# Linear attention, routed experts and a gated product on one core: order of the experts' second product, parts of the last rows' sum, store of the last group, and place of the routing's gathers

## What was changed

- In the experts' second product TensorE finishes the first block of 128 rows before it begins the second, and signals each; `delta` of a block waits for that block alone. At the start of a tile TensorE begins with the first two of three parts of `xg_lo`.
- In the switch to the gated product the high parts of both blocks are added ahead of the low parts. ScalarE casts the first weight block between its two casts of `delta`, and GpSimd's last sums wait for the low parts.
- The last group's output is produced, scaled and stored bank by bank: three stores of 256 KB with a semaphore each in place of one of 768 KB; the last six parts of the product come in another order.
- The load of the first expert's second weights is issued only when the first two row gathers have landed. Half of the comparison `til_oh` stands ahead of the wait for the first table. Two of the fills are shorter, 19 to 14 and 3 to 2.

```diff
@@ -333,6 +333,8 @@
         yf_done = sem("yf_done")
+        part_done = sem("part_done")
+        end_done = [sem(f"end_done{k}") for k in range(KD)]
         oa_done = sem("oa_done")
@@ -410,6 +412,8 @@
             load_w1(0, expert(0))
+            for i in range(SB):
+                sp.wait_ge(xg_in[i], 16)
             with sp.Fori(0, tiles) as t:
@@ -446,8 +450,10 @@
                 store_group(g)
-            store_group(GROUPS - 1)
-            sp.wait_ge(o_out, 16 + 16 * GROUPS)
+            for k in range(KD):
+                sp.wait_ge(end_done[k], 1)
+                sp.dma_start(out[k * P:(k + 1) * P, (GROUPS - 1) * GT:GROUPS * GT], o_sb[:, k, :]).then_inc(o_out, 16)
+            sp.wait_ge(o_out, 16 * GROUPS + 16 * KD)
 
@@ -598,6 +604,7 @@
             pool.sem_inc(turns, 1)
+            pool.wait_ge(dlo_done, SB)
             sums(last)
@@ -752,9 +759,12 @@
             link(nc.vector.reciprocal(gate, gate), gate_done)
+            half = UNITS // 2
+            link(nc.vector.tensor_tensor(til_oh[:, 0:half], down(til_i[:, 0:half], half, COLS), along(iota_p[:, 0:COLS], half, COLS),
+                                         ALU.is_equal))
             dve.wait_ge(tab0_done, 1)
             link(nc.vector.tensor_scalar(idx_first[:], TAB0, float(N), None, ALU.add), tables0)
-            link(nc.vector.tensor_tensor(til_oh, down(til_i, UNITS, COLS), along(iota_p[:, 0:COLS], UNITS, COLS),
+            link(nc.vector.tensor_tensor(til_oh[:, half:], down(til_i[:, half:], half, COLS), along(iota_p[:, 0:COLS], half, COLS),
                                          ALU.is_equal))
@@ -795,10 +805,10 @@
                                             ALU.is_equal).then_inc(group_done, 1)
-                ready(dve, gy_done, t)
                 ready(dve, keep_done, t)
...
                 for i in range(SB):
+                    ready(dve, gy_done, t * SB + i)
                     nc.vector.tensor_scalar(delta[:, i, :], GY[i],
@@ -831,10 +841,13 @@
                                             ALU.subtract).then_inc(glo_done, 1)
-                if ahead:
-                    split_x(g + 1)
+                dve.wait_ge(o_out, g * 16 + 16)
+                if not ahead:
+                    dve.wait_ge(part_done, 4)
+                    nc.vector.tensor_scalar(o_sb[:, 1, :], OP[1], 1.0 / 6.0, None, ALU.mult).then_inc(end_done[1], 1)
+                    return
+                split_x(g + 1)
                 ready(dve, yf_done, g * K2 + (K2 - 1))
-                dve.wait_ge(o_out, g * 16 + 16)
                 nc.vector.tensor_scalar(o_sb[:, 2, :], OP[2], 1.0 / 6.0, None, ALU.mult).then_inc(ov_done, 1)
@@ -929,6 +942,7 @@
             with act.Fori(0, tiles) as t:
+                ready(act, gy_done, t * SB + (-1))
                 act.wait_ge(w2_in_s, t * 16 + 16)
@@ -942,7 +956,6 @@
                 keep(t + 1)
-                ready(act, gy_done, t)
 
@@ -964,10 +977,15 @@
                     nc.scalar.copy(g_hi[:, i, :], g6[i]).then_inc(ghi_done, 1)
-                if ahead:
-                    split_x(g + 1)
+                act.wait_ge(o_out, g * 16 + 16)
+                if not ahead:
+                    act.wait_ge(part_done, 3)
+                    nc.scalar.activation(o_sb[:, 0, :], OP[0], ACT.Copy, scale=1.0 / 6.0).then_inc(end_done[0], 1)
+                    act.wait_ge(part_done, 6)
+                    nc.scalar.activation(o_sb[:, 2, :], OP[2], ACT.Copy, scale=1.0 / 6.0).then_inc(end_done[2], 1)
+                    return
+                split_x(g + 1)
                 ready(act, yf_done, g * K2 + (K2 - 1))
-                act.wait_ge(o_out, g * 16 + 16)
                 for i in (0, 1):
@@ -977,8 +995,9 @@
                 nc.scalar.copy(d_hi[:, i, :], delta[:, i, :]).then_inc(dhi_done, 1)
-            ready(act, w1l_done, tiles * KD + (KD - 1))
-            split_block(0)
+                if i == 0:
+                    ready(act, w1l_done, tiles * KD + (KD - 1))
+                    split_block(0)
             split_x(0, TP_FIRST)
@@ -1099,7 +1118,7 @@
             pe.matmul(RANK, before[:], oneh.rearrange("p e i -> p (e i)"), start=False, stop=True).then_inc(rank_done, 1)
-            fill(19)
+            fill(14)
 
@@ -1117,7 +1136,7 @@
             table(TAB, vals, 0).then_inc(tab_done, 1)
-            fill(3)
+            fill(2)
 
@@ -1142,27 +1161,29 @@
                 ready(pe, w1l_done, t * KD + (KD - 1))
-                ready(pe, xgl_done, t * 2 + 1)
+                ready(pe, xgl_done, t * 2)
                 for f in range(K1):
...
                     for k in range(KD):
+                        if f == 0 and k == 2:
+                            ready(pe, xgl_done, t * 2 + 1)
                         c = slice(f * P, (f + 1) * P)
...
                 transpose_g(t + 1)
-                free(pe, delta_done, t * SB + (SB - 1), SB)
-                for f in range(K1):
-                    if f % HB == 0:
-                        ready(pe, w2l_done, t * QH + f // HB)
-                        ready(pe, hl_done, t * QH + f // HB)
-                    for i in range(SB):
-                        c = slice(i * P, (i + 1) * P)
+                for i in range(SB):
+                    free(pe, delta_done, t * SB + i, SB)
+                    c = slice(i * P, (i + 1) * P)
+                    for f in range(K1):
+                        if i == 0 and f % HB == 0:
+                            ready(pe, w2l_done, t * QH + f // HB)
+                            ready(pe, hl_done, t * QH + f // HB)
                         ins = three_part(GY[i], h_hi[:, f, c], h_lo[:, f, c], w2_hi[:, f, :], w2_lo[:, f, :],
                                          f == 0, f == K1 - 1)
-                ins.then_inc(gy_done, 1)
+                    ins.then_inc(gy_done, 1)
 
@@ -1173,16 +1194,18 @@
 
+            def out_part(g, f, k):
+                c = slice(KD * P + k * P, KD * P + (k + 1) * P)
+                ready(pe, glo_done, g * K2 + f)
+                return three_part(OP[k], wm_hi[:, f, c], wm_lo[:, f, c], g_hi[:, f % 3, :], g_lo[:, f % 3, :],
+                                  f == 0, f == K2 - 1)
+
             def out_block(g, f):
-                i, nf = f % 3, g * K2 + f
-                ready(pe, glo_done, nf)
                 if f == 0:
...
                 for k in range(KD):
-                    c = slice(KD * P + k * P, KD * P + (k + 1) * P)
-                    ins = three_part(OP[k], wm_hi[:, f, c], wm_lo[:, f, c], g_hi[:, i, :], g_lo[:, i, :],
-                                     f == 0, f == K2 - 1)
+                    ins = out_part(g, f, k)
                 ins.then_inc(yf_done, 1)
@@ -1200,10 +1223,13 @@
                         out_block(g, f - 2)
-                out_block(g, K2 - 2)
                 if ahead:
+                    out_block(g, K2 - 2)
                     transpose_group(g + 1)
-                out_block(g, K2 - 1)
+                    out_block(g, K2 - 1)
+                else:
+                    for k, f in ((0, K2 - 2), (1, K2 - 2), (0, K2 - 1), (1, K2 - 1), (2, K2 - 2), (2, K2 - 1)):
+                        out_part(g, f, k).then_inc(part_done, 1)
 
@@ -1212,15 +1238,15 @@
             pe.sem_inc(pe_turns, 1)
-            for i in range(SB):
-                pe.wait_ge(dlo_done, i + 1)
-                for k in range(KD):
-                    c = slice(k * P, (k + 1) * P)
-                    pe.matmul(TP_FIRST[k], d_hi[:, i, c], in_group[:, i, :], start=False, stop=False, skip_group_check=True)
-                    ins = pe.matmul(TP_FIRST[k], d_lo[:, i, c], in_group[:, i, :], start=False, stop=(i == SB - 1),
-                                    skip_group_check=True)
-                    if i == SB - 1:
-                        ins.then_inc(tp_done, 1)
+            for part, split_done in ((d_hi, dhi_done), (d_lo, dlo_done)):
+                for i in range(SB):
+                    pe.wait_ge(split_done, i + 1)
+                    final = part is d_lo and i == SB - 1
+                    for k in range(KD):
+                        ins = pe.matmul(TP_FIRST[k], part[:, i, k * P:(k + 1) * P], in_group[:, i, :], start=False,
+                                        stop=final, skip_group_check=True)
+                        if final:
+                            ins.then_inc(tp_done, 1)
             with pe.Fori(0, GROUPS - 1) as g:
```

## What the kernel has to compute

```python
# 1. linear attention with decay: B, H, S, D = 4, 8, 768, 48; then x is (3072, 384)
y[:, :, t] = r_t . (state + (u * k_t) v_t);  state = w_t * state + k_t v_t
# 2. routed experts: 8 experts, 384 -> 1024 -> 384, top one, only rows whose skip score is positive
do_compute = x @ w_skip > 0
e_idx = argmax(xc @ w_gate);  gate_w = softmax(...)[e_idx]
for e in range(8):
    h = maximum(xc[mask] @ w1[e], 0);  y[mask] = gate_w[mask, None] * (h @ w2[e])
out[do_compute] = xc + y
# 3. gated product: 384 -> 2048 -> 384
h = x @ w_in
g = h * clip(h + 3, 0, 6) / 6
return g @ w_out
```

## Baseline

| what | value |
|---|---|
| median of three runs (lowest, highest) | 731.5 us (731.34, 732.75) |
| time of the profiled execution | 731.95 us |
| its span in the profile | 730.0 us, mean granted clock 0.989 |
| busy, share of the span | TensorE 703.5 us (96%), VectorE 434.0 us (59%), ScalarE 288.7 us (40%), GpSimd 159.3 us (22%) |
| share of TensorE in the chain that ended last | 83% |
| DMA, issue to landing (median) | store of `out` 768 KB: 3.9 us; load of a `wm_in` block 384 KB: 3.2 us; stores of `xa` and `xb` 192 KB: 2.6 and 3.4 us; load of expert weights 1536 KB: 6.5 us |

### Profiler output for the unedited kernel

The page is one execution under the profiler, slowest core; times in us unless marked ns, Lnnn a source line. Parts: engine busy times, 40 slices in busy tenths (PEclk is TensorE's granted clock), DMA queues, the critical chain, the costliest instruction groups (busy, mean ns, idle before and its releaser), DMA issues.

```text
span 730.0 us, 14084 instructions
## 1 busy us (share of the span) xinstructions
PE 703.5 (96%) x5073; PEld 609.4 (83%) x5073; DVE 434.0 (59%) x604; ACT 288.7 (40%) x529; POOL 159.3 (22%) x200
## 2 busy tenths in 40 slices
PE   5989898989999999989999999999999999999997
PEld 4877777779999999988888888888888888888885
DVE  6999999974888888886644333433343343334332
ACT  2324243413655555556444232432333343324332
POOL 8644444312555555520000000000000000000000
PEclk9999999998999999999999999999999999999999
DMA  8998897127555555645322000200020020001001
GB/s 337 341 303 304 289 299 262 68 74 273 215 211 214 207 211 211 223 145 144 95 65 87 0 0 0 87 0 0 13 73 0 0 86 0 0 0 43 1 1 44
DMA packets 27310, 89.92 MB, mean 123 GB/s; under 512 B 3794, under 2 KB 13198, under 8 KB 22036
## 3 DMA queue, kind: packets, MB, share of 16 engines
q1 hardware_dynamic: 17232, 74.03, 28.9%
q10 hardware_dynamic: 7236, 9.67, 3.7%
q0 software_dynamic: 2816, 5.88, 2.3%
HBM read 73.07 MB, written 17.32 MB: 124 GB/s over the span
## 4 chain that ended last, share of the span: by engine, by line
PE 83%; DVE 9%; issue 3%; ACT 1%; POOL 1%; ACTq 1%; DMA 1%; DVEq 0%; SPq 0%; PEldq 0%; POOLq 0%
PE psum L1135 24%; PE psum L1137 24%; PE psum L1136 24%; PE psum L1067 3%; DVE attention L620 3%; DVE attention L639 2%; DVE attention L656 2%; PE psum L1095 1%; DVE attention L647 1%; PE psum L1016 1%; PE psum L1079 1%; PE psum L1173 1%; PE psum L1131 1%; PE psum L1110 1%; POOL attention L479 1%
## 5 line engine op out<-in xcount | busy, mean ns | idle before, releaser
L828 DVE SCALAR_TENSOR_TENSOR last<-last,psum 128x512 f32<-128x512 f32 x96 | 66.1, 688 | 154.0 <-ACT last L963 154.0
L963 ACT ACTIVATE last<-psum,three 128x512 f32<-128x512 f32 x96 | 66.1, 689 | 151.8 <-PE psum L1137 151.8
L1135 PE MATMUL psum<-xT_hi,wm_hi 128*128 128x512 f32 x288 | 112.2, 390 | 0.6 <-DVE xT_lo L813 0.6
L1135 PE MATMUL psum<-g_hi,wm_hi 128*128 128x512 f32 x288 | 112.6, 391 | 0.0
L1137 PE MATMUL psum<-g_hi,wm_lo 128*128 128x512 f32 x288 | 112.2, 390 | 0.0
L1137 PE MATMUL psum<-xT_hi,wm_lo 128*128 128x512 f32 x288 | 112.2, 389 | 0.0
L1136 PE MATMUL psum<-xT_lo,wm_hi 128*128 128x512 f32 x288 | 112.1, 389 | 0.0
L1136 PE MATMUL psum<-g_lo,wm_hi 128*128 128x512 f32 x288 | 112.1, 389 | 0.0
L832 DVE TENSOR_TENSOR g_lo<-last,g_hi 128x512 fp32r<-128x512 f32 x96 | 66.5, 693 | 67.3 <-ACT g_hi L966 67.3
L966 ACT CAST g_hi<-last 128x512 fp32r<-128x512 f32 x96 | 59.7, 622 | 74.7 <-DVE last L828 74.7
L1135 PEld LDWEIGHTS psum<-xT_hi,wm_hi 128*128 128x128 f32 x288 | 54.1, 188 | 12.4 <-issue 1.0
(11 more groups left out here) (153 smaller groups left out, 1183.2 us busy)
## 6 DMA issues: line engine op xcount, KB each, us to landing
experts<-w_in_dram SPq DMA_DIRECT2D x17, 1536.0 KB, 6.5
attention<-wrkv_dram SPq DMA_DIRECT2D x24, 1024.0 KB, 7.3
attention<-wrkv_dram SPq DMA_DIRECT2D x24, 260.0 KB, 4.0
last<-wm_in_dram SPq DMA_DIRECT2D x16, 384.0 KB, 3.2
xa_dram<-attention ACTq DMA_DIRECT2D x24, 192.0 KB, 2.6
xb_dram<-attention ACTq DMA_DIRECT2D x24, 192.0 KB, 3.4
x_in<-xb_dram SPq DMA_DIRECT2D x6, 768.0 KB, 5.3
out_dram<-last SPq DMA_DIRECT2D x6, 768.0 KB, 3.9
```

Of the source, the lines that this page charges most:

```text
L828: nc.vector.scalar_tensor_tensor(out=g6[i], in0=rel[i], scalar=6.0, in1=FP[i], op0=ALU.min, op1=ALU.mult).then_inc(g6_done, 1)
L963: nc.scalar.activation(rel[i], FP[i], ACT.Relu, bias=three[:, 0:1]).then_inc(rel_done, 1)
L1135: pe.matmul(dst, a_hi, b_hi, start=first, stop=False)
```

## Measured

New time over old: 0.9973, so close to no change.

| what | before | after |
|---|---|---|
| median (lowest, highest), 20 runs each | 731.79 us (730.48, 732.75) | 730.02 us (726.78, 731.99) |
| ratio, with its 95% interval | | 0.9973 (0.9962 to 0.9984) |
| profiled execution, its span, its mean granted clock | 731.95 us, 730.0 us, 0.989 | 730.94 us, 729.2 us, 0.988 |
| TensorE busy in it | 703.5 us | 704.0 us |

The change takes 1.8 us off the median. The spread is as telling: the executions before lie within 2.3 us, those after within 5.2 us, and the shortest is 5.0 us under the median of before.

A forecast was written before the change was run, and what follows sets the result against it. TensorE was taken to bound the kernel nearly everywhere the change acts; routing 1.5, switch 1.3 and end 1.5 sum to 4.3 us, from 731.5 to 727.2, set at 727.4 us for the clock, range 725.6 to 729.5 us (8 in 10).

The forecast's parts named there:

- the routing term: Routing: fewer fill passes, half the comparison off the path, earlier gathers and an earlier tile start save 1.5 us.
- I count 1.5 us for the whole: Routing: the total saving taken for fills, comparison, gathers and tile start together, 1.5 us.
- the early start of a tile: First tile's start: the tile begins 0.3 us before the last `xg_lo`.
- the other moves: Routing: first table 1.0 to 1.4 us earlier, half the 1.22 us comparison off the path, gathers issued about 1 us earlier.
- The new order gives nothing there by itself: Experts' second product: TensorE has no idle time (50.00 us busy of 50.00), so the new order gains nothing by itself.
- the fills: Routing: 38 passes take 5.87 us; ten fewer bring the first table forward by up to 1.5 us, 1.0 to 1.4 taken.
- The rival of 736 us: First tile's first product: fewer fills leave 1.2 GHz, some 9 us more, about 736 us; slower by over 0.2%: 0.04.
- The switch: Experts to gated product: TensorE idled 1.43 us for `d_lo`; early `delta` and high parts first save 1.3 us.
- The end: Last scaling (1.08 us) and store (3.9 us): going bank by bank, about 0.6 us scaling each, saves about 1.5 us.

The follow-up runs named there:

- the long one: Profiled execution, 734.64 us, of the changed kernel with fills 19 and 3 and ScalarE's first row copy split from the gates; that kernel's median 730.17 us, ratio 0.9975.

## Looking back

### Why the prediction missed

The forecast was 727.4 us with a range of 725.6 to 729.5 us, from three savings: 1.5 us in routing, 1.3 us in the switch from the experts to the gated product, 1.5 us at the end. Measured were 730.02 us, 0.5 us above the range, and less than half of the forecast gain.

- **Main cause: the routing term.** The step that failed is "I count 1.5 us for the whole". With the shorter fills, the split comparison and the held-back load taken out again, and all else of the change kept, the kernel took 728.1 us; with them, 730.0 us. Of the 1.5 us, 0.3 us were for the early start of a tile, which stays in both; the other moves were to give 1.2 us and gave none. By the medians they cost 1.9 us; that they cost anything is not clear of noise (ratio 0.9941 to 0.9973 against 0.9962 to 0.9984). These 3.1 us between forecast and medians are more than the miss of 2.6 us (727.4 to 730.0), since the rest of the change gave 3.5 us (731.6 to 728.1) where 3.1 us were forecast.
- **First half of it: the experts' loop was taken for bound by TensorE alone.** "The new order gives nothing there by itself" held (140.96 us for the experts in both profiles), but the loop has a second chain beside TensorE: GpSimd scatters a tile's rows, and 0.8 us later SyncE issues the next load of second weights. In one traced execution, of a variant with the old fills, the load started ahead of the second scatter's end. The scatters then took 7.0 us to land instead of 2.9, a tile 18.1 us instead of 17.6, and the rhythm kept itself: 3.6 us lost, at a mean clock of 0.995. A wait that keeps the loads behind the scatters took the kernel with the old fills from 731.5 to 727.0 us, with intervals apart, and the changed kernel from 730.0 to 726.5 us, with intervals that overlap. With the wait a traced execution that had the same early order lost nothing. That this is what lengthens the changed kernel's own long executions (6 of the 14 at 0.995 took 729.9 to 732.0 us) is inferred from the wait's effect; no trace of one was taken. That the held-back load and the split comparison together bring it about shows in the medians (731.5 us with both and the old fills, 728.5 with the load alone, 728.1 with neither); how they shift the first tiles was not traced.
- **Second half: the fills.** The prediction took 38 passes at 5.87 us and so ten at 1.5 us. That row came from a stretch where the clock was at 0.50 for 3 us; at full clock 38 passes took 4.40 us. And it expected the first table 1.0 to 1.4 us earlier. At full clock it came no earlier: its matmuls began at 162.17 us with 38 passes and with 28, held by the position comparisons both times. Only where the clock is low in 158 to 162 us do fewer passes help (162.20 instead of 163.74 us in the kernel before). The split comparison ended VectorE's work for the second table 0.5 us earlier (168.06 instead of 168.57 us with the old fills), but that table's matmuls began at 169.05 instead of 168.94 us. So at full clock the two moves had close to nothing to give.
- **What the short fills cost.** With them 10 of 40 executions of the changed kernel and its variants ran at a mean clock of 0.988 or below, with the old ones 1 of 49, and such an execution took longer than the others of its kernel, by the medians 2.8 us with the load issued at once and 4.3 us with the wait added. The short fills alone, put into the kernel before, took 732.1 us, ratio 1.0019 (1.0007 to 1.0031). In the changed kernel's profiled execution TensorE sits idle 1.53 us, the granted clock falls to 0.50 from 164 to 179 us, the matmuls of the second table take 5.29 instead of 3.87 us, and the first tile begins at 180.76 us: 2.1 us later than in the profile before, which had a low clock at other places, and 4.7 us later than in the shortest execution with the old fills (176.04 us). The Trainium skill ("TensorE: Matmul & The Clock Gate", Part 1: The HAM clock gate) says that the lower clock is the default and activity releases it; a fall behind idle time, as in this trace, agrees. But that this gap is what brings the fall is not shown: with the load issued at once TensorE was idle 1.54 us at the same place and the clock stayed full until 165 us, and with the old fills, after 0.41 us of idle time, it fell to 0.50 from 166 us too.
- **The rival of 736 us**, half the clock through the first tile's first product for 9 us more, did not come true. It had the right mechanism in the wrong place and size: the clock was back (0.90 from 180 to 181 us, then 1.00) when the first tile began at 180.76 us, and what it cost lay ahead of it.
- **The switch**, forecast at 1.3 us, gave 0.9. The wait for the low part that it was to remove did go. ScalarE's cast of the first weight block stands between the two casts of `delta`, and waited 1.44 us for its load; the second cast began at 323.39 us although its input was there at 322.69. This was read from the trace and not tried.
- **The end**, forecast at 1.5 us, gave 1.9: from the last matmul's end to the end of the span it takes 3.1 instead of 5.0 us. One bank scales in 0.60 us, as forecast, but the stores of 256 KB landed in 2.1 us (median), where 2.6 to 3.2 us had been allowed.
- **The range** was too narrow because all terms were read from one execution. The times before lay within 2.3 us; nothing in the forecast asked whether the change could widen that, and after it they lay within 5.2 us.

On the scatter the Trainium skill has a sentence that bears ("DMA: Bandwidth & Descriptors", Queues, rings and completion order): each DMA engine takes turns between the queues that have work for it, a packet at a time. By that rule the scatter of 128 rows would be slowed beside a load of 1536 KB, and 7.0 against 2.9 us agrees; the packets themselves were not traced. The gathers of rows point the same way: they took 5.8 us in the changed kernel's profiled execution, where the first one is issued 1.3 us behind the start of the load of the first weights, and 3.6 us in the long one, where it is issued 4 to 5.5 us behind it. In both rhythms some small transfer meets a load; what counts is whether the chain behind it has slack.

### What to carry to other kernels

An engine that is busy all the time does not make a loop safe: look for the smallest gap in the chain beside it (here 0.8 us between a scatter and the next large load), and ask whether a shift of the start can close it. Order such a pair by a semaphore rather than by luck; here such a wait took 3.5 and 4.4 us off the median, the second clear of noise. Where a change moves the start-up, time it several times and look at the spread before one profile is believed: the same code had executions of 726 and of 732 us. And before fills are cut, read at which clock they were timed and what the work behind them really waits for: here it waited for VectorE, and the shorter fills brought low clocks instead of an earlier table.

### What the runs showed of the hardware

- A scatter of 128 rows by an indirect transfer landed in 2.9 us (median) where it was out 0.8 us ahead of a load of 1536 KB, and in 7.0 us where the load started ahead of its end; the loads themselves took 7.5 instead of 6.7 us.
- VectorE's subtraction of 128x768 elements took 0.95 us alone, 3.15 to 3.2 us where GpSimd's two sums (1.87 us) began about 0.5 us after it, 2.4 to 2.5 us where they began 0.2 to 0.3 us ahead of it, and 1.31 us where they began 1.4 us ahead of it.
- A mean granted clock does not tell long executions from short ones: at 0.995 the kernel with the old fills took from 726.3 to 732.5 us.
- The lower clock in routing stands at other places from one execution to the next: in the kernel before from 158 to 162 and from 172 to 179 us, in the changed kernel from 163 to 180 us without a break, with the old fills put back once from 165 to 179 us and once only from 165.5 to 169 and from 172 to 175.5 us.
